# Exponential of masked scores with its row sums, values product on two column halves, o turned back by one product with the logits, values one step later

## The edit

The mask becomes 0 or -1e9 and is added to the scores; ScalarE takes the exponential of the sum in place, with the row sum as a second output. The order per tile is therefore compare, add, exponential, transpose, where the exponential stood beside the compare. A small GpSimd operation adds 1e-9 to the sums. v loses its column of ones. The values product writes 64 output partitions, with key chunks 0 and 1 into partitions 0 to 63 and chunks 2 and 3 into 64 to 127; the last chunk is split between them by queries. One product with a matrix of two stacked identities and gate weights adds both halves, turns the output back and makes the logits, all 73 columns. GpSimd scales the logits. The values and the product after them run one group later, ahead of the next transposes. The six score tiles at the start use two pairs of banks, and the early parts stand in other places of the step.

```diff
 def scores(r, n, bank=0, slots=1):
-    hold(pe, evac, BIAS + t)
+    hold(pe, evac, BIAS + t - slots + 1)
...
 def values(r, k, tiles=range(GROUP)):
     for two, at, width in runs:
-        for c in range(KC):
-            mm = pe.matmul(ps[0:VW, 4, at:at + width], v_sb[:, a, two, c, :],
-                           pT_sb[:, c, at:at + width], start=c == 0, stop=c == KC - 1)
+        half = width // 2
+        for c in range(3):
+            for low in range(2):
+                if c == 2:
+                    chunk, q = KC - 1, slice(at + half * low, at + half * low + half)
+                else:
+                    chunk, q = c + 2 * low, slice(at, at + width)
+                mm = pe.matmul(ps[D * low:D * low + D, 4, q], v_sb[:, a, two, chunk, :], pT_sb[:, chunk, q],
+                               start=c == 0, stop=c == 2)
...
 def turn_back(r, k):
-    for j in range(GROUP):
-        pe.transpose(ps[:, 5, j * VW:(j + 1) * VW], oT_sb[:, j * P:(j + 1) * P], id_sb[0:VW, 0:VW])
     a = GROUP * k // TPU
     for j in range(GROUP):
-        mm = pe.matmul(ps[:, 5, LG + j * GW:LG + (j + 1) * GW], oT_sb[0:D, j * P:(j + 1) * P],
-                       wg_sb[:, bass.ds((r % (H // 2)) * (2 * GW) + a * GW, GW)], start=True, stop=True)
+        mm = pe.matmul(ps[:, 5, j * XW:(j + 1) * XW], oT_sb[:, j * P:(j + 1) * P],
+                       wg_sb[:, bass.ds((r % (H // 2)) * (2 * XW) + a * XW, XW)], start=True, stop=True)
...
 # TensorE, one step
+    ahead(k, 0)
+    if k > 0 or not first:
+        values(*before(r, k))
+    slot(r, k, 0)
+    turn(r, GROUP * k)
+    ahead(k, 1)
+    if k > 0 or not first:
+        turn_back(*before(r, k))
+    turn(r, GROUP * k + 1)
+    ahead(k, 2)
+    slot(r, k, 1)
+    turn(r, GROUP * k + 2)
...
 # ScalarE
-        act.wait_ge(p_done, BIAS + 2 * TPU * r + n - GROUP + 1)
-        act.activation(e_sb[:, j, :], s_at(n % RING), ACT.Exp,
-                       bias=nmax[:, k % 2, j:j + 1]).then_inc(exped, 1)
+    act.wait_ge(added, BIAS + 2 * TPU * r + n + 1)
+    act.activation(p_at(j)[:, 0:S], p_at(j)[:, 0:S], ACT.Exp, bias=nmax[:, k % 2, j:j + 1],
+                   accum_out=psum[:, k % 2, j:j + 1]).then_inc(p_done, 1)
...
-    act.activation(oT_sb[:, :], ps[0:VW, 4, 0:GROUP * P], ACT.Identity, bias=guard).then_inc(oT_done, 1)
+    act.activation(oT_sb[:, :], ps[:, 4, 0:GROUP * P], ACT.Copy).then_inc(oT_done, 1)
...
 # GpSimd, one tile
-    pool.tensor_scalar(p_at(j)[:, 0:S], s_at(n % RING), top[:, k % 2, j, ROUNDS - 1, 7:8], None,
-                       ALU.is_ge).then_inc(masked, 1)
-    pool.tensor_tensor(p_at(j)[:, 0:S], p_at(j)[:, 0:S], e_sb[:, j, :],
-                       ALU.mult).then_inc(p_done, 1)
+    pool.tensor_scalar(p_at(j)[:, 0:S], s_at(n % RING), top[:, k % 2, j, ROUNDS - 1, 7:8], -BIG,
+                       ALU.is_lt, ALU.mult).then_inc(masked, 1)
+    pool.tensor_tensor(p_at(j)[:, 0:S], p_at(j)[:, 0:S], s_at(n % RING),
+                       ALU.add).then_inc(added, 1)
...
 # VectorE, the last three tiles
-    dve.scalar_tensor_tensor(out=p_at(j)[:, 0:S], in0=s_at(n % RING),
-                             scalar=top[:, (GROUPS - 1) % 2, j, ROUNDS - 1, 7:8], in1=e_sb[:, j, :],
-                             op0=ALU.is_ge, op1=ALU.mult).then_inc(p_done, 1)
+    dve.tensor_scalar(p_at(j)[:, 0:S], s_at(n % RING), top[:, (GROUPS - 1) % 2, j, ROUNDS - 1, 7:8], -BIG,
+                      ALU.is_lt, ALU.mult).then_inc(masked, 1)
+    dve.tensor_tensor(p_at(j)[:, 0:S], p_at(j)[:, 0:S], s_at(n % RING), ALU.add).then_inc(added, 1)
```

More of the change, by code:

```diff
@@ L61 @@
 GW = E + 1
-VW = D + 1
+XW = D + GW
+BIG = 1e9
+EPS = 1e-9
 NEG = -3.4028235e38
-LG = GROUP * VW
 EARLY = E
 SURE = TOKENS // P - EARLY
-SMALL = B * GW + 1 + E + E + 1 + P + P + 32 + COLS + 1 + 1 + COLS + P
+SMALL = B * GW + 1 + E + E + 1 + P + P + 32 + COLS + 1 + COLS + P
 def build(nc, qk, v, wg, w1, w2, ident, small, cand, tokid, out):
@@ L81, in build @@
         small_sb = sb("small_sb", [P, SMALL])
-        wg_sb = sb("wg_sb", [D, H * GW])
+        wg_sb = sb("wg_sb", [P, H * XW])
         x_sb = sb("x_sb", [P, COLS * MODEL])
         qk_sb = sb("qk_sb", [P, 2, 2, S + HALF])
-        v_sb = sb("v_sb", [P, 2, 2, KC, VW])
+        v_sb = sb("v_sb", [P, 2, 2, KC, D])
         s_sb = sb("s_sb", [P, RING * S])
         work = sb("work", [P, GROUP, S])
-        e_sb = sb("e_sb", [P, GROUP, S])
         p_sb = sb("p_sb", [P, GROUP * SP_])
         pT_sb = sb("pT_sb", [P, KC, GROUP * P])
-        oT_sb = sb("oT_sb", [VW, GROUP * P])
+        oT_sb = sb("oT_sb", [P, GROUP * P])
         top = sb("top", [P, 2, GROUP, ROUNDS, 8])
         nmax = sb("nmax", [P, 2, GROUP])
+        psum = sb("psum", [P, 2, GROUP])
+        psum_eps = sb("psum_eps", [P, 2, GROUP])
         rinv = sb("rinv", [P, 2, GROUP])
+        lraw = sb("lraw", [P, 2, GROUP * GW])
         w1_sb = sb("w1_sb", [P, 2 * DC * F])
@@ L208, in build @@
         nmax_done = sem("nmax_done")
-        exped = sem("exped")
+        masked = sem("masked")
+        added = sem("added")
         p_done = sem("p_done")
-        masked = sem("masked")
+        eps_done = sem("eps_done")
+        part_done = sem("part_done")
         rinv_done = sem("rinv_done")
@@ L280, in early_parts @@
         def early_parts():
-            at = [(q, j) for q in range(FROM, STEPS - 1) for j in range(SLOTS)]
+            at = [(q, j) for q in range(FROM, STEPS - 1) for j in range(SLOTS)][1:]
             parts = [("turn", 0)] + [(c, t) for t in range(EARLY) for c in range(CHUNKS)]
@@ L366, in _, with scores @@
             pe.sem_inc(hT_ps, BIAS)
-            def scores(r, n):
+            def scores(r, n, bank=0, slots=1):
                 a, i = divmod(n, TPU)
@@ L381, in scores @@
                         d = slice(D * half, D * half + D)
-                        mm = pe.matmul(ps[o, half, 0:HALF], qk_sb[d, a, two, q], qk_sb[d, a, two, S:S + HALF],
+                        mm = pe.matmul(ps[o, bank + half, 0:HALF], qk_sb[d, a, two, q], qk_sb[d, a, two, S:S + HALF],
                                        start=True, stop=True)
@@ L444, in early_routes @@
             def early_routes(k, j):
-                if (k, j) == (1, 0):
+                if (k, j) == (1, 1):
                     pe.wait_ge(idb_ready, 1)
@@ L449, in early_routes @@
                     code_rows(1, 6, 0).then_inc(early_code_ps, 1)
-                elif (k, j) == (2, 0):
+                elif (k, j) == (2, 1):
                     count = early_rows[0]
@@ L454, in early_routes @@
                               start=True, stop=True).then_inc(early_base_ps, 1)
-                elif (k, j) == (2, 2):
+                elif (k, j) == (3, 0):
                     row = early_rows[2]
@@ L466, in early_routes @@
                     mm.then_inc(early_place_ps, 1)
-                elif (k, j) == (3, 0):
+                elif (k, j) == (3, 1):
                     pe.wait_ge(early_marked, 2)
@@ L529, in early_part, with before @@
                         early_turn_rows(t + 1)
-            def step(r, last):
-                for k in range(GROUPS):
[L534 to L551, removed]
+            def before(r, k):
+                return (r, k - 1) if k > 0 else (r - 1, GROUPS - 1)
@@ new lines, in slot, with step, ahead @@
+            def slot(r, k, j):
+                if isinstance(r, int) and r == ROUND0:
+                    early_routes(k, j)
+                for c, t in early(r, k, j):
+                    early_part(c, t)
+            def step(r, first, last):
+                def ahead(k, j):
+                    n = GROUP * (k + 2) + j
+                    if n < 2 * TPU:
+                        scores(r, n)
+                    elif not last:
+                        scores(r + 1, n - 2 * TPU)
+                for k in range(GROUPS):
+                    ahead(k, 0)
[10 more added lines that the diff above has]
+                    turn(r, GROUP * k + 2)
@@ L553, in _ @@
             for n in range(2 * GROUP):
-                scores(0, n)
+                scores(0, n, n % 2 * 6, 2)
             pe.wait_ge(consts_in, 64)
-            with pe.Fori(0, ROUND0) as r:
-                step(r, False)
+            step(0, True, False)
+            with pe.Fori(1, ROUND0) as r:
+                step(r, False, False)
             for r in range(ROUND0, UNITS // 2):
-                step(r, r == UNITS // 2 - 1)
-            pe.wait_ge(idb_ready, 1)
+                step(r, False, r == UNITS // 2 - 1)
@@ L565, in _ @@
+            values(UNITS // 2 - 1, GROUPS - 1, range(GROUP - 1))
+            values(UNITS // 2 - 1, GROUPS - 1, range(GROUP - 1, GROUP))
+            turn_back(UNITS // 2 - 1, GROUPS - 1)
             pe.wait_ge(code_ready, 2)
@@ L686, in _, with take, exponentiate @@
             act.sem_inc(x_done, BIAS)
+            act.sem_inc(p_done, BIAS)
             act.sem_inc(hT_done, BIAS)
             act.sem_inc(y_done, BIAS)
-            def take(r, n):
+            def take(r, n, bank=0):
```

(151 more changed lines are left out.)

18 lines of the change are left out of this document (5 added, 13 removed).

## What the kernel has to compute

```python
scores = q @ k.T / sqrt(64)                      # 4 batches, 8 heads, 576 x 576
kth = np.partition(scores, -32, axis=-1)[..., -32:-31]
scores = np.where(scores >= kth, scores, -1e9)   # the 32 largest of each row stay
attn = np.exp(scores - scores.max(-1))
attn = attn / (attn.sum(-1) + 1e-9)
x = heads_joined(attn @ v)                       # (4, 576, 512)
logits = x @ w_gate                              # 8 experts
local = sigmoid(x @ w_local)
e[s] = argmax(logits[s]) if s == 0 or local[s] < 0.5 else e[s - 1]
out[s] = softmax(logits[s])[e[s]] * (relu(x[s] @ w1[e[s]]) @ w2[e[s]])
```

## Where the time went without the edit

| | |
|---|---|
| median of three runs | 1068.45 us (1067.37 to 1069.41) |
| the profiled execution: its time, its span | 1066.98 us, 1065.2 us |
| PE matmul busy | 883.1 us (83%) |
| DVE busy | 763.8 us (72%) |
| ACT busy | 424.8 us (40%) |
| POOL busy | 518.9 us (49%) |
| compare on POOL (L1143), mean | 1729 ns x141 |
| multiply on POOL (L1147), mean | 1422 ns x141 |
| Exp on ACT (L705), mean | 768 ns x144 |
| granted TensorE clock, whole span | 0.877 |

### Its profile

How to read it: one execution, slowest core, us unless ns; L and a number is a source line. 1 busy time by engine, 2 the same in 40 slices (tenths; PEclk the granted TensorE clock), 3 DMA queues, 4 the chain that set the end, 5 groups by cost and what they waited for, 6 DMA issues and landing times. The chain is left out here.

```text
span 1065.2 us, 15601 instructions
## 1 busy us (share of the span) xinstructions
PE 883.1 (83%) x3880; PEld 502.2 (47%) x3881; DVE 763.8 (72%) x1614; ACT 424.8 (40%) x865; POOL 518.9 (49%) x461
## 2 busy tenths in 40 slices
PE   2777787777787776889999898999854999999996
PEld 1444454444444443654555555555444444444442
DVE  6999999999999999997977888789834111111110
ACT  2455555454554553355455455555430011111110
POOL 0676666676566764565655657565601111111011
PEclk9988777878876786699999999999975899999999
DMA  2170101001000040104154244263140017433700
GB/s 105 51 312 34 47 11 36 14 34 46 13 34 13 33 135 2 45 22 154 70 223 159 66 168 168 77 241 138 51 171 20 30 61 307 188 135 138 286 31 26
DMA packets 17430, 103.70 MB, mean 97 GB/s; under 512 B 2702, under 2 KB 5262, under 8 KB 13264
## 3 DMA queue, kind: packets, MB, share of 16 engines
q1 hardware_dynamic: 10560, 57.76, 14.7%
q10 hardware_dynamic: 2960, 33.91, 8.0%
q0 software_dynamic: 3840, 11.28, 3.1%
HBM read 93.50 MB, written 10.75 MB: 98 GB/s over the span
## 5 line engine op out<-in xcount | busy, mean ns | idle before, releaser
L1143 POOL TENSOR_SCALAR p_sb<-s_sb,top 128x576 f32<-128x576 f32 x141 | 243.8, 1729 | 114.0 <-DVE top L888 107.7
L888 DVE MAX8 top<-work 128x8 f32<-128x576 f32 x432 | 298.1, 746 | 0.0
L1147 POOL TENSOR_TENSOR p_sb<-p_sb,e_sb 128x576 f32<-128x576 f32 x141 | 200.5, 1422 | 44.7 <-POOL p_sb L1143 23.1
L896 DVE MATCH_REPLACE8 work<-top,work 128x576 f32<-128x576 f32 x288 | 211.0, 743 | 0.0
L415 PE MATMUL ps<-pT_sb,v_sb 128*65 128x256 f32 (+3 forms) x960 | 200.2, 372 | 9.8 <-ACT pT_sb L713 9.8
L392 PE MATMUL ps<-id_sb,p_sb 128*128 128x128 f32 x720 | 128.5, 319 | 81.6 <-POOL p_sb L1147 74.3
L713 ACT ACTIVATE pT_sb<-ps 128x640 f32<-128x640 f32 x144 | 101.6, 705 | 200.1 <-PE ps L392 199.9
L415 PEld LDWEIGHTS ps<-pT_sb,v_sb 128*65 128x65 f32 x960 | 121.2, 159 | 97.1 <-issue 80.3
L1069 DVE TENSOR_SCALAR moe<-ps 128x512 f32<-128x512 f32 x30 | 20.7, 691 | 193.1 <-PE ps L625 193.1
L392 PEld LDWEIGHTS ps<-id_sb,p_sb 128*128 128x128 f32 x720 | 94.1, 162 | 129.4 <-issue 128.5
L382 PE MATMUL ps<-qk_sb 64*128 64x288 f32 (+1 forms) x640 | 137.7, 564 | 10.4 <-DMA qk_sb<-in_qk 5.9
(11 more groups left out here) (138 smaller groups left out, 738.0 us busy)
## 6 DMA issues: line engine op xcount, KB each, us to landing
w_sb<-in_w SPq DMA_DIRECT2D x16, 2048.0 KB, 12.9
w_sb<-in_w ACTq DMA_DIRECT2D x16, 2048.0 KB, 10.7
qk_sb<-in_qk SPq DMA_DIRECT2D x16, 864.0 KB, 4.7
v_sb<-in_v SPq DMA_DIRECT2D x16, 325.0 KB, 2.9
x_dram<-x_sb SPq DMA_DIRECT2D x2, 1024.0 KB, 5.9
x_dram<-x_sb SPq DMA_DIRECT2D x2, 768.0 KB, 5.1
x_dram<-x_sb SPq DMA_DIRECT2D x2, 256.0 KB, 2.4
x_dram<-x_sb SPq DMA_DIRECT2D x2, 128.0 KB, 5.6
```

The costliest lines, as they stand in the source:

```text
L888: dve.max(top[:, par, j, rnd, :], src).then_inc(chain, 1)
L896: dve.match_replace(work[:, j, :], top[:, par, j, rnd, :], src, NEG).then_inc(chain, 1)
L1143: pool.tensor_scalar(p_at(j)[:, 0:S], s_at(n % RING), top[:, k % 2, j, ROUNDS - 1, 7:8], None, ALU.is_ge).then_inc(masked, 1)
L1147: pool.tensor_tensor(p_at(j)[:, 0:S], p_at(j)[:, 0:S], e_sb[:, j, :], ALU.mult).then_inc(p_done, 1)
```

## Timing with the edit

The kernel now needs 3.1% less time.

The changed kernel took 1033.19 us (median of four runs, 1031.01 to 1034.73) beside 1067.91 us for the kernel before (with a fourth run): a ratio of 0.9687, 95% interval 0.9661 to 0.9714. The profiled execution took 1033.68 us, with a span of 1031.7 us.

What follows compares the result with a forecast made beforehand. The prediction took VectorE to bound attention's first stage and TensorE with early experts the second. From 1068.5 us it took 38 for the relief, added 4 for the drain, took 1 for first stage and start: about 1033, stated 1035, range 1020 to 1054.

Steps and rivals of the forecast that it cites:

- the first stage, bound by VectorE, would hardly move: Attention from 200 to 300 us: VectorE, busy 98.41 of 100 us, sets the pace and nothing shortens its work.
- the second stage was bound by TensorE: Attention from 500 to 700 us: TensorE with early experts is the limit, busy 89.59 and 92.50, VectorE about 84.
- column halves with 128 rows run at once: Values product of a group: five chunks become two and a half, from 3.41 us to about 1.7 us.
- The strongest way to slower: Column halves do not overlap and the exponential lengthens the way to the next scores: about 1080 us; slower had chance 0.08.
- some 2.4 us a group: TensorE's saving per group: values to about 1.7 us, turning back and logits from 0.37 and 0.83 to about 0.5 us.
- this saving counts in 24 groups (58 us): Second stage of attention: TensorE's saving per group was taken over 24 groups, 58 us of TensorE work.
- VectorE's idle time, 45 us in the stage: Second stage: the gain is limited to what VectorE idles, 16 us in each 100, about 45 us.
- The gain of 38 us from the relief: Second stage: some 38 us expected out of about 45, since expert parts still stand in TensorE's order.
- the exponential behind the add would stay off the path: Exponential of 0.77 us between GpSimd's add and the transpose: hidden by values one group later, except at the end.
- GpSimd's compare was counted at 1.73 us: GpSimd's mask work before the exponential: compare 1.73 us and add 1.42 us.
- The drain of 4 us: End of attention: a later drain and two VectorE operations for one cost about 4 us.
- Less clock for a less busy TensorE: Second stage: TensorE may be granted less clock, as in the first (0.77); why the range reaches up to 1054 us.

Runs made afterwards that it cites:

- x6: The kernel after with only the old exponential and compare put back, new order and relief kept: 1034.99 us, ratio 0.9700 to the kernel before.

## Review

### Why the prediction was right, and where it was not

The main cause of the gain of 34.7 us lies in the second stage of attention, from about 465 us on, where eight expert tiles run beside it: TensorE does 1.88 us less for each group of three tiles, and the score tiles that VectorE waits for stand ahead of the expert parts. VectorE's idle time before the first search of a group fell from 49.9 to 12.4 us in all. The two causes can be told apart. TensorE's relief alone (values on column halves, one product to turn back), put into the kernel before, brought it from 1067.1 to 1046.6 us (20.5 us). The new order on top of that brought 1035.0 us (11.6 us). The exponential of the masked scores on top of both brought 1033.2 us; those 1.8 us are not clear of noise. The three add up to 33.9 us, and 34.7 us were measured. How the gain divides depends on which part goes in first: order and new exponential without the relief took 1058.9 us beside 1066.5 for the kernel before (7.6 us), and the relief on top of them gave 25.7 us.

- That the first stage, bound by VectorE, would hardly move: right. Between 200 and 300 us VectorE was busy 98.50 us, before 98.41.
- That the second stage was bound by TensorE, and that its relief would let VectorE run through: right where the new order is in. With the values product alone put back on the full array the kernel took 1056.9 us, with the turn back put back too 1058.9 us.
- That column halves with 128 rows run at once, read from products on quarters of the array that took 0.72 us together: right. (Those were eight records, which are four 32-bit products and not eight: the 144 logit products of the kernel before, three a group, leave 288 records at L429.) The values of a group went from 3.41 to 1.84 us. The strongest way to slower, no overlap, fell with that.
- The size of the relief, "some 2.4 us a group": too large. The single product was put at 0.5 us and took 0.89 us, and the saving was 1.88 us.
- That this saving counts in 24 groups (58 us): too many. VectorE's first search of the 31st group starts at 466.4 us in the kernel before and at 467.3 us in the kernel after, so nothing is gained up to there; all of the gain comes in the 17 groups behind it, some 2.1 us each.
- That VectorE's idle time, 45 us in the stage, is the most that can be gained: it holds. The kernel before leaves VectorE idle for 46 us between 400 and 760 us. But 16 us in each 100 is true only from 500 us on; between 400 and 500 us it was 5 us.
- The gain of 38 us from the relief: this is the term that was mis-sized. Alone it gave 20.5 us, and in the new order 25.7 us. In the old order an expert part of 3.7 us stood between the second and the third score tile of a group, and with the relief in VectorE still waited up to 4.4 us for such a tile. That the prediction still met the time is in part luck: the new order, which it counted only as cover for the exponential, gave another 11.6 us.
- That the exponential behind the add would stay off the path because values run one step later: right, and it needed the order more than was said. With the new exponential in the old order the kernel took 1100.9 us without the relief and 1090.1 us with it, both slower than before. In both, about 13 us are waits in the first routing, and ScalarE had every copy of the next scores behind an exponential, so these times are not the price of TensorE's old order alone.
- GpSimd's compare was counted at 1.73 us; with the multiply in the same instruction it took 2.22 us. It stayed hidden: GpSimd still waited 95.3 us for VectorE in all, and with the old compare and exponential put back the time did not change beyond noise (1035.0 us).
- The drain of 4 us: it was 1.8 us. The first stage and the start gave nothing that could be seen, where 1 us had been counted.
- Less clock for a less busy TensorE: it did not come in the stage that mattered (0.97 and 0.98 between 500 and 700 us, before 0.97). With the relief alone the clock was a little lower (0.93 between 500 and 600 us, with TensorE busy for 85.87 us). In the first stage it fell from 0.77 to 0.72 (busy for 66.59 us, before 74.55), off the path. That the clock follows how busy TensorE is was the author's estimate, and was not shown: x6 had 0.93 between 500 and 600 us at 89.98 us busy, where the kernel before had 0.97 at 89.59.

What stays open: how the 11.6 us divide between values one step later, the score tiles ahead of the expert parts, and the new places of those parts. The timelines show the second; none was run alone. The new order without relief and with the old exponential was not run either. Nor was it separated what ScalarE's order and the places of the first routing cost in the two kernels with the new exponential and the old order, or whether the lower clock holds a part of what the relief alone fell short.

### What to carry to other kernels

Two engines were near their limits in one stage here (between 500 and 600 us TensorE was busy for 89.59 us and VectorE for 83.53). What could be gained by relieving one was the other's idle time (46 us), and how much of it came back hung on the order of the relieved engine's program (20.5 us in the old order, 32.1 us with the new one): put what the other engine waits for ahead of the long blocks. A part that lengthens a chain (here the exponential behind the mask) cost nothing that could be measured in one order (1033.2 us, without it 1035.0) and in another went with a kernel 34 us slower (some 13 us of these are waits elsewhere, in the first routing), so test parts together with the order that they came with. The values products of a group, paired on column halves with 64 output columns each at 128-row depth, took 1.84 us here, where one after the other with 65 columns they took 3.41 us; for that pairing the change dropped the 65th column, the ones for the sums.

### What the runs showed of the hardware that was not expected

GpSimd took 2225 ns for a compare followed by a multiply over 576 columns, and 1729 ns for the compare alone (1730 ns in x6, which has the new order and the old compare): the second operation in one instruction was not free there. On VectorE the same two-operation instruction took 519 ns (mean of the last three tiles):

```profile
L1021 DVE TENSOR_SCALAR p_sb<-s_sb,top 128x576 f32<-128x576 f32 x3 | 1.6, 519 | 0.0
```

ScalarE's exponential with a row sum leaves a record of its own behind each (ACTIVATION_READ_ACCUMULATOR, 144 of them in the kernel after, 0.19 us each), and it overlaps its neighbours: one ran from 600.79 to 600.99 us, where its exponential ended at 600.91 and the next instruction started at 600.89. In the kernel with the relief alone three small ones over 32 columns started at 559.55, 559.86 and 560.16 us, each followed by its record, so one costs about 0.31 us in all. Over 576 columns the exponential with a row sum held ScalarE for 0.76 us in the kernel after (it started at 600.13 us, the next instruction at 600.89), where three without a row sum ran in 2.1 us, 0.70 us each. Here ScalarE had room for it: it was busy for 57.73 us between 500 and 600 us.
